# Moving half of the early weight splits of GpSimd from batch 0 into batch 1, the exponent's bias to ScalarE, and two splits of x ahead of the last transposes

## What was changed

Three things. GpSimd makes two low parts a pair in batch 0 (`UP` 4 becomes 2, so ScalarE makes 8 high parts there and not 16), and in batch 1 both parts of 24 units: 4, 4, 2, 2 before the normalisation of pairs 0 to 3 and 4, 4, 4, 0 after it, where it was 5, 5, 5, 1 after it. The bias of the downsampled exponent, the negative scaled maximum, is made by ScalarE just before its exponent, in every batch. At the end of batch 0, ScalarE and VectorE split the x of pairs 0 and 1 before they copy the last pair's transposes, and of pair 2 behind these copies.

```diff
--- before.py
+++ after.py
@@ -30,7 +30,7 @@
 SCALE_D = SCALE / (FACTOR * FACTOR)
 NEG = -1.0e9
 U1, U2 = 2 * F1, 3 * F2
-UP = 4
+UP = 2
 U_EARLY = UP * PAIRS
 BANK = 12
 GU = 4
@@ -527,16 +527,19 @@
             for u in range(UP * j, UP * j + UP):
                 split_unit(u, u, hi_here=False)
 
-        def batch(b, units=(0,) * PAIRS):
+        def batch(b, units=((0, 0),) * PAIRS):
 
             first = U_EARLY
             for j in range(PAIRS):
                 value_sums(Narrow, b, j)
+                before, after = units[j]
+                for u in range(first, first + before):
+                    split_unit(u, u)
                 normalise(Narrow, b, j, 0)
                 normalise(Narrow, b, j, 1)
-                for u in range(first, first + units[j]):
+                for u in range(first + before, first + before + after):
                     split_unit(u, u)
-                first += units[j]
+                first += before + after
             scale_y(b - 1)
 
         def scale_y(c):
@@ -551,7 +554,7 @@
                 g.tensor_tensor(y_tile(c, t), y_tile(c, t), rinv[:, t:t + 1].to_broadcast([P, 512]), ALU.mult).then_inc(y_scaled, 1)
 
 
-        batch(1, (5, 5, 5, 1))
+        batch(1, ((4, 4), (4, 4), (2, 4), (2, 0)))
         with pool.Fori(2, B) as b:
             batch(b)
         def gate_sum(f, step):
@@ -616,6 +619,8 @@
 
         def exp_of_down(kind, b, j, s):
             n = PAIRS * b + j
+            act.wait_ge(dmax_ready, 2 * n + s + 1)
+            a.activation(dbias[0:QT, s, :], dmax[0:QT, s, :], ACT.Copy, scale=-SCALE_D).then_inc(dbias_ready, 1)
             act.wait_ge(dbias_ready, 2 * n + s + 1)
             free = n - kind.lag
             if not (isinstance(free, int) and free < 0):
@@ -662,9 +667,6 @@
             for u in range(UP * j, UP * j + UP):
                 act.wait_ge(group_in[u // GU], 16)
                 a.activation(part_of(u // BANK, u % BANK, 0), raw_of(u // BANK, u % BANK), ACT.Copy).then_inc(unit_hi, 1)
-        copy_down(Wide, 0, PAIRS - 2)
-        copy_pt(Wide, 0, PAIRS - 1, 0)
-        copy_pt(Wide, 0, PAIRS - 1, 1)
 
         def split_x(c, attention, tiles=range(KT)):
             for k in tiles:
@@ -774,7 +776,11 @@
                 a.activation(junk, YB[t], ACT.Square, accum_out=ssq[:, t:t + 1]).then_inc(ssq_ready, 1)
             act.wait_ge(ssq_ready, TT * c + TT)
 
-        split_x(0, True, range(KT - 1))
+        copy_down(Wide, 0, PAIRS - 2)
+        split_x(0, True, range(KT - 2))
+        copy_pt(Wide, 0, PAIRS - 1, 0)
+        copy_pt(Wide, 0, PAIRS - 1, 1)
+        split_x(0, True, range(KT - 2, KT - 1))
         copy_down(Wide, 0, PAIRS - 1)
         split_x(0, True, range(KT - 1, KT))
         with act.Fori(0, ACH) as c:
@@ -908,8 +914,6 @@
             u = 2 * (PAIRS * b + j) + s
             dve.wait_ge(down_scores, u + 1)
             v.tensor_reduce(dmax[0:QT, s, :], kind.sd[s].rearrange("p (t k) -> p t k", k=SD), axis=AX.X, op=ALU.max).then_inc(dmax_ready, 1)
-            dve.wait_ge(dmax_ready, u + 1)
-            v.tensor_scalar(dbias[0:QT, s, :], dmax[0:QT, s, :], -SCALE_D, None, ALU.mult).then_inc(dbias_ready, 1)
 
         def less_max(kind, b, j, s):
             less_local_max(kind, b, j, s)
@@ -948,9 +952,6 @@
             if j >= 1:
                 copy_ptd(Wide, 0, j - 1, 1)
             sum_up(Wide, 0, j, 1)
-        add_up(Wide, 0, PAIRS - 2)
-        copy_ptd(Wide, 0, PAIRS - 1, 0)
-        copy_ptd(Wide, 0, PAIRS - 1, 1)
 
         def split_x(c, tiles=range(KT)):
             for k in tiles:
@@ -1070,7 +1071,11 @@
 
         v.memset(spare[:, 0:1], 0.0).then_inc(g_done, NH)
         v.memset(spare[:, 1:2], 0.0).then_inc(y_copied, TT)
-        split_x(0, range(KT - 1))
+        add_up(Wide, 0, PAIRS - 2)
+        split_x(0, range(KT - 2))
+        copy_ptd(Wide, 0, PAIRS - 1, 0)
+        copy_ptd(Wide, 0, PAIRS - 1, 1)
+        split_x(0, range(KT - 2, KT - 1))
         add_up(Wide, 0, PAIRS - 1)
         split_x(0, range(KT - 1, KT))
         with dve.Fori(0, ACH) as c:
```

## The computation

```python
# attention, for each of 4 x 8 heads: q, k, v are 576 x 64
q_d, k_d, v_d = (mean over groups of 4 rows of q, k, v)           # 144 x 64
out_up    = repeat(softmax(scale * q_d @ k_d.T) @ v_d, 4, rows)
scores    = where(|i - j| < 4, scale * q @ k.T, -1e9)             # 576 x 576, a band
out_local = softmax(scores) @ v
x = (out_up + out_local), heads side by side                      # 2304 x 512
# first MLP, d_ff 2048
h = x @ w_in;  x = (h * cos(h)) @ w_out
# second MLP, d_ff 1536
xn = x / sqrt(mean(x * x) + 1e-6) * rms_g
g = xn @ w_gate;  out = (g * sigmoid(g) * (xn @ w_val)) @ w_out2
```

## Baseline

| of the kernel before | us |
|---|---|
| median of 3 runs (lowest, highest) | 972.03 (971.94, 973.83) |
| span of the profiled execution | 972.3 |
| TensorE busy in it | 951.9 (98%) |
| VectorE, ScalarE, GpSimd busy | 591.2, 411.0, 308.9 |
| 10 to 50 us (batch 0): TensorE busy, GpSimd busy | 34.4, 33.4 of 40 |
| 80 to 140 us (chunk 0 with batch 1): TensorE, GpSimd | 60.0, 48.1 of 60 |

### One profiled run, no edit

The page is one execution under the profiler, slowest core; times in us unless marked ns, Lnnn a source line. Parts: engine busy times, 40 slices in busy tenths (PEclk is TensorE's granted clock), DMA queues, the critical chain, the costliest instruction groups (busy, mean ns, idle before and its releaser), DMA issues.

```text
span 972.3 us, 17493 instructions
## 1 busy us (share of the span) xinstructions
PE 951.9 (98%) x6104; PEld 848.5 (87%) x6104; DVE 591.2 (61%) x1225; ACT 411.0 (42%) x889; POOL 308.9 (32%) x366
## 2 busy tenths in 40 slices
PE   7899999999999999999999999999999999999998
PEld 5678888888888899999989988899899899999997
DVE  6668777776876675675768554445644456544344
ACT  4435445544644454454544433334422234433232
POOL 5948873221422165486474220011200002000000
PEclk9999999999999999999999999999999999999999
DMA  9622211111111134354345665555565555575631
GB/s 290 219 71 99 79 54 54 54 53 54 53 55 53 50 128 150 130 195 169 140 161 185 261 210 148 152 157 159 146 217 151 152 161 162 154 227 162 163 98 65
DMA packets 66173, 132.31 MB, mean 136 GB/s; under 512 B 7088, under 2 KB 7216, under 8 KB 66096
## 3 DMA queue, kind: packets, MB, share of 16 engines
q1 hardware_dynamic: 66096, 131.27, 42.8%
HBM read 104.50 MB, written 26.74 MB: 135 GB/s over the span
## 4 chain that ended last, share of the span: by engine, by line
PE 91%; POOL 3%; DVE 2%; issue 1%; ACT 1%; DMA 1%; SPq 0%; POOLq 0%; ACTq 0%; DVEq 0%
PE ps L1268 28%; PE ps L1270 27%; PE ps L1269 27%; POOL W L519 2%; PE ps L1187 1%; PE ps L1204 1%; PE ps L1342 1%; PE ps L1245 1%; PE ps L1221 1%; PE ps L1237 1%; DMA qk<-qk 1%; PE ps L1224 1%; DVE xs L960 0%; POOL vg_more L493 0%; POOL prob L505 0%
## 5 line engine op out<-in xcount | busy, mean ns | idle before, releaser
L1268 PE MATMUL ps<-xo,wu 128*128 128x384 f32 x504 | 168.7, 335 | 1.5 <-DVE gate_a L1090 1.5
L1269 PE MATMUL ps<-xo,wu 128*128 128x384 f32 x504 | 169.9, 337 | 0.0
L1270 PE MATMUL ps<-xo,wu 128*128 128x384 f32 x504 | 169.4, 336 | 0.0
L1268 PE MATMUL ps<-xs,W 128*128 128x384 f32 x384 | 134.6, 350 | 0.9 <-DVE xs L960 0.9
L1270 PE MATMUL ps<-xs,W 128*128 128x384 f32 x384 | 130.5, 340 | 0.0
L1269 PE MATMUL ps<-xs,W 128*128 128x384 f32 x384 | 130.1, 339 | 0.0
L1268 PE MATMUL ps<-W,ring 128*128 128x512 f32 x288 | 116.4, 404 | 0.1
L1270 PE MATMUL ps<-W,ring 128*128 128x512 f32 x288 | 113.4, 394 | 0.0
L1269 PE MATMUL ps<-W,ring 128*128 128x512 f32 x288 | 113.2, 393 | 0.0
L751 ACT ACTIVATE ub<-ub,consts 128x384 f32<-128x384 f32 x96 | 59.1, 616 | 104.9 <-DVE ub L1049 104.2
L1268 PEld LDWEIGHTS ps<-xo,wu 128*128 128x128 f32 x504 | 94.7, 188 | 8.2 <-DVE gate_a L1090 1.8
(11 more groups left out here) (132 smaller groups left out, 1730.4 us busy)
## 6 DMA issues: line engine op xcount, KB each, us to landing
wu<-wsplit SPq DMA_DIRECT2D x252, 256.0 KB, 2.8
wsplit<-wp SPq DMA_DIRECT2D x84, 256.0 KB, 2.0
W_raw<-w SPq DMA_DIRECT2D x8, 1024.0 KB, 14.6
qk<-qk SPq DMA_DIRECT2D x14, 576.0 KB, 4.2
gv<-wgv SPq DMA_DIRECT2D x12, 512.0 KB, 3.7
vw<-vwin SPq DMA_DIRECT2D x14, 384.0 KB, 3.2
out<-XY SPq DMA_DIRECT2D x18, 256.0 KB, 3.6
vg<-vgrp SPq DMA_DIRECT2D x26, 144.0 KB
```

What stands on the lines that cost most here:

```text
L1268: t_.matmul(dst, a_lo, b_hi, start=first, stop=False, skip_group_check=True)
L1269: t_.matmul(dst, a_hi, b_lo, start=False, stop=False, skip_group_check=True)
L1270: return t_.matmul(dst, a_hi, b_hi, start=False, stop=last, skip_group_check=True)
```

## A guess before measuring

GpSimd ends batch 0's chain with TensorE close behind; TensorE bounds chunk 0. About 12 us lost there less 4.5 us won in batch 0 gives 7.5 us slower: 979.5 us, 8 times in 10 between 974.5 and 985.

## Timing with the edit

The edit cost 0.65% of the run time.

The changed kernel took 979.26 us (median of 4 runs, 977.58 to 980.98), the kernel before 972.44 us beside it. The ratio is 1.0065, 95% interval 1.0052 to 1.0078: slower by 6.8 us. Measured again later: 978.98 us against 972.37 us, ratio 1.0063, interval 1.0048 to 1.0077.

The account below looks back on a forecast made before the run.

Parts of the forecast that it names:

- TensorE bounds chunk 0, and a wait there is pure loss: First MLP chunk beside batch 1's attention: TensorE never idle from 80 to 140 us, so waits at transposes are pure loss.
- Four more units fit in GpSimd's idle time before pair 0: Chunk 0, before pair 0's normalisation: four of GpSimd's 24 units, 2.63 us each, fit in its idle time.
- Eight units between pair 0 and pair 1, less 1.3 us of slack: Chunk 0: eight units instead of five between these normalisations; 1.3 us of slack between pair 1's normalisation and transposes goes against it.
- Six units in place of five, twice, 2.6 us each, with no more slack to come: Chunk 0, the two gaps after pair 1's normalisation: six units instead of five in each, at 2.63 us a unit.
- the five units of the forecast: Chunk 0, between normalisations: five more units in all, 13.1 us of GpSimd's work.
- could add a little: Chunk 0: a drop of TensorE's rate during its waits at the transposes could add a little; no size given.
- The forecast of about 12 us: Chunk 0: five more units, 13.1 us, less 1.3 us of slack, make TensorE wait about 12 us at the transposes.
- Batch 0 gives back 4.5 us: Batch 0: TensorE regains only its own waits (2.1, 2.0, 0.9, about 1 us), less some cost of x splits: 4.5 us.
- The x splits ahead of the last copies cost some back: End of batch 0: x splits now ahead of the last copies cost back some of the gain; no separate size.
- The bias was taken as part of batch 0 only: Batch 0: TensorE can give back 2.0 us of waits on copies that VectorE's bias step held up.

## Afterwards

### Why the prediction was right

The prediction was 979.5 us, slower, and the measured time 979.26 us. The main cause of the loss is where GpSimd's new work stands: between two pairs' normalisations in chunk 0, the stage of the first MLP in which batch 1's attention runs along and which TensorE bounds. A unit is one 128x512 piece of the weights, split there into both parts. In the profiled run TensorE waited 6.7 and 1.8 us for GpSimd and lost 3.9 us more at its lower clock behind these waits, 12.4 us in all, against what batch 0 and later stages gave back. With the same work of GpSimd put at other places (20 units in batch 1, at most five between two normalisations) the kernel took 969.3 us; with eight of them in the first gap it took 978.3 us. With the whole change but for the units it took 969.65 us.

Point by point.

- *TensorE bounds chunk 0, and a wait there is pure loss.* Right. The kernel before had no wait of TensorE there before batch 2's attention, and nothing of the 6.6 us wait of the run with 8, 3 and 4 units in the gaps came back, though its later gaps were lighter.
- *Four more units fit in GpSimd's idle time before pair 0.* Right: GpSimd had stood idle for 11.1 us there, and in the changed kernel TensorE did not wait at pair 0.
- *Eight units between pair 0 and pair 1, less 1.3 us of slack.* Right: three units more at 2.63 us each are 7.9 us, less 1.3 gives 6.6 us, and the trace has 6.69 us.
- *Six units in place of five, twice, 2.6 us each, with no more slack to come.* The mis-sized term: the slack. The sum took the 1.3 us of pair 1 for all pairs. In the kernel before pair 2 was normalised at 117.3 us and its transposes began at 120.3, 3.0 us later; pair 3 was normalised at 138.8 and transposed at 141.5, 2.7 us later (GpSimd's last step for it, then TensorE's first transposes):

```profile
138.14 0.66 POOL L508 TENSOR_TENSOR probd<-probd,recip 72x288 f32<-72x288 f32 x1
141.46 0.49 PE L1221 MATMUL ps<-ident,prob 128*128 128x128 f32 x3
```

From the end of pair 0's normalisation to that of pair 3's first half GpSimd took 62.9 us before and 76.0 us in the changed kernel: 13.1 us more, just the five units of the forecast. Less the 2.7 us of slack of pair 3 that is about 10.5 us; counted from pair 0's transposes, TensorE came to pair 3's 10.8 us later. But for 0.1 us these are the two waits (8.5 us) and the lower clock behind the first one (2.2 us). The wait was 0 at pair 2 and 1.84 us at pair 3, and would have been longer with the clock up, as GpSimd sets when pair 3 may start. Three other traces with these units fit: TensorE's step from pair 0's transposes to pair 3's took 76.9, 76.9 and 77.2 us (76.6 us in the changed kernel), with waits of 7.7, 8.7 and 8.3 us; in the first and the last TensorE's rate was still low at pair 0, and the waits came out shorter.
- *A drop of TensorE's rate "could add a little".* Behind the last wait it added 1.7 us in the profiled run, 12.4 us with the 10.8. The forecast of about 12 us met this because a slack too small by 1.4 us and a clock loss left out of the sum, 1.7 us, ran against each other. That part of the agreement is luck; the wait at pair 1 and GpSimd's 13.1 us are not.
- *Batch 0 gives back 4.5 us.* The traces show 5.8 us from the first attention matmul to pair 0's transposes in chunk 0; 3.1 us of it are waits (7.5 us before, 4.4 us after). But in the profiled run of before, TensorE's last matmuls at the slower rate started at 62.8 us. In the run with the bias alone, a change worth 0.3 us in the median, its last matmuls at the slower rate started at 57.5 us, with nearly the same waits (7.2 us), and it took 68.40 us for that stretch where before took 70.60. So about 2 of the 5.8 us are that one run's, and about 3.6 us the change's. Of the waits that were to go, 2.1 us for GpSimd and 0.9 us for x went, and the 2.0 us before the values fell to 1.1 us.
- *The x splits ahead of the last copies cost some back.* Right. TensorE waited 2.7 us for VectorE's copy. With the first of these copies ahead of the splits again and the second behind one of them, and only that, the wait was 0.7 us and the changed kernel took 977.5 us, 979.0 us beside it without that.
- *The bias was taken as part of batch 0 only.* It also gave about 1.0 us in batches 2 and 3: every kernel with the bias on ScalarE took 827.1 to 827.3 us from pair 3's last transposes to the end, where those without took 828.2 to 828.3. By itself it is within the noise of the medians (972.23 against 972.54 us). With the 3.6 us of batch 0 about 4.6 us come back, the forecast's 4.5 us from two places and not one.

Put together, 12.4 less 4.6 us is a loss of 7.8 us where the clock falls twice, and 10.8 less 4.6 is 6.2 us where it falls once; the medians say 6.8 and 6.6 us.

One sum by medians: the units alone cost 7.3 us (979.85 against 972.54), bias and order together gain 2.9 us (969.65). The whole loses 6.8 us and not 4.4. The parts do not add, and the order of the last copies is the greater part of it. With all the units still in batch 0, GpSimd ends so late that splitting x before the last copies delays little: TensorE waited 0.6 us at those transposes, and 1.2 us with the bias still on VectorE. With the units gone from there it waited 0.7 us in the old order and 2.7 us in the new one. With the copies moved the whole change loses 5.1 us, and 6.6 us beside it without that. The 0.7 us left are within the noise.

What stays open: in which runs TensorE's clock rises early or late at the start of chunk 0, in how many it falls behind the second wait, and why the run with one wait of 6.8 us (eight, six and five units in the gaps) had two times at 976.8 and two at 979.8 us.

### What to carry to other kernels

Work that is moved off one critical engine must be checked against each gap of the in-order stream that will wait for it: units between two normalisations times 2.63 us, against TensorE's time from transpose to transpose (21 to 23 us) less what already stands there. Read the slack at each gap, not at the first alone: it was 1.3, 3.0 and 2.7 us here, and the slack at the last gap that is overrun counts for the sum. The average load says nothing: GpSimd was busy 80% of that stage before the change, and 20 units in place of 16 cost nothing or 9.0 us by their order alone. Count a wait of TensorE with the clock behind it (here 1.6 to 2.2 us extra, where it fell), but not where a later wait for the same engine would have taken that time anyway. Where an engine is nearly as bound as the one relieved, take only its own waits as the gain.

### What the runs showed of the hardware

- Behind a wait of 1.84 us TensorE's granted clock fell from 1.00 to 0.50 in all three traces that have such a wait, and in the first of them it was back between 150 and 152 us, for work that resumed at 147.7. In the run with 6, 7 and 6 units in the gaps, a wait of 1.73 us left the clock at 1.00, and it fell behind waits of 2.96 and 1.94 us; with the units alone moved, a wait of 1.45 us at pair 3 cost nothing behind it (2.75 us between the transposes). The mean clocks of the runs without a trace (0.996 and not 0.994 in six of ten) suggest that the same kernel does not fall there every time.
- The clock row of the profile page shows full clock from the start, but matmuls of 384 columns stood 0.32 us apart in the first microseconds of chunk 0, just as at a granted clock of 0.50, and 0.17 to 0.18 us later. Batch 0's transposes (three of 128x128) took 0.90 us, as behind the first wait at 0.50, and 0.49 us in chunk 0. I take batch 0 as run at the lower level, though the clock column doesn't show it. In the kernel before (start and length of TensorE's matmuls):

```profile
62.16 0.52 PE L1268 MATMUL ps<-xs,W 128*128 128x384 f32 x1
62.48 0.52 PE L1269 MATMUL ps<-xs,W 128*128 128x384 f32 x1
...
63.10 0.33 PE L1268 MATMUL ps<-xs,W 128*128 128x384 f32 x1
63.27 0.34 PE L1269 MATMUL ps<-xs,W 128*128 128x384 f32 x1
```

- VectorE's bias, two numbers a partition, took 0.16 to 1.17 us. When it started while an instruction of GpSimd ran, it ended with that instruction: all eight of batch 0, from 0.18 to 1.17 us long, end 0.02 to 0.04 us behind the end of the GpSimd instruction that was running, as 37.84 + 0.18 = 38.02 beside 37.27 + 0.72 = 37.99 for a normalisation, and 31.84 + 1.17 = 33.01 beside 27.68 + 5.31 = 32.99 and 42.97 + 1.17 = 44.14 beside 38.81 + 5.30 = 44.11 for a run of splits. In the whole kernel 25 of 32 end so; the five that found GpSimd idle took 0.16 to 0.17 us. The same value on ScalarE took 0.19 to 0.21 us in all 32 cases. Timeline of the kernel before:

```profile
31.84 1.17 DVE L912 TENSOR_SCALAR dbias<-dmax 72x2 f32<-72x2 f32 x1
...
37.27 0.72 POOL L505 TENSOR_TENSOR prob<-prob,recip 128x320 f32<-128x320 f32 x1
37.84 0.18 DVE L912 TENSOR_SCALAR dbias<-dmax 72x2 f32<-72x2 f32 x1
...
38.81 5.30 POOL L519 TENSOR_TENSOR W<-W_raw,W 128x512 fp32r<-128x512 f32 x4
...
42.97 1.17 DVE L912 TENSOR_SCALAR dbias<-dmax 72x2 f32<-72x2 f32 x1
```

The Trainium skill's page "GPSIMD Engine Reference", section "1. Specifications", says that GpSimd shares its SBUF interfaces with VectorE, and that VectorE's instructions in a 2-port mode or with two SBUF inputs contend with it. The trace agrees that the two contend, though no row shows the mode of the bias instruction, and adds that even a two-column instruction can lose 1 us to it.
